# First MLP of an attention and two-MLP kernel: the leaky ReLU made whole on ScalarE and VectorE instead of as a ReLU and a linear product, with its output product three slots behind

## What was changed

ScalarE now copies h times 0.01 from PSUM into a new SBUF tile g1 (it takes the place of its ReLU), VectorE takes the maximum of h and g1 in place, and ScalarE rounds that to g1_hi in a second pass. The low half, g1 minus g1_hi, is now from SBUF alone and made by VectorE in some slots (12 of 16 in the first block, 6 of 16 later) and by GpSimd in the others. The linear product of each block is gone, and so are the matmuls that made its matrix, the load of the transposed weight, and the factor 0.99. The first MLP's output product is three slots behind (LAG1 is 3). A bank of h1 comes free after the maximum (g1_made); before, after the low half. Ahead of the loop and in the first iteration the weights' splits, now by quarters, are shared out to GpSimd's slots.

```diff
@@ -38,7 +38,22 @@
 SUB = TB // P
 RING = 4
 HBANKS = 2
-LAG1, LAG2 = 2, 3
+LAG1, LAG2 = 3, 3
+
+
+FIRST_LOW1_BY_DVE = (0, 1, 2, 3, 4, 5, 6, 7, 8, 10, 12, 15)
+LOW1_BY_DVE = (8, 9, 10, 11, 12, 15)
+
+
+SPLIT_W1I_SLOT = {0: 1, 2: 2, 5: 3}
+SPLIT_W2I_SLOT = {1: 0, 3: 1, 4: 2, 6: 3}
+SPLIT_W2O_SLOT = {8: 0, 9: 1, 10: 2, 11: 3}
+
+
+def low1_tiles(j, by_dve):
+
+    chosen = FIRST_LOW1_BY_DVE if isinstance(j, int) and j == 0 else LOW1_BY_DVE
+    return tuple(s for s in range(FC) if (s in chosen) == by_dve)
 QUARTERS = 4
...
@@ -168,6 +182,7 @@
         pT_lo = [sb(f"pT_lo{k}", TB, F32R) for k in range(KC)]
         x_hi, x_lo = sb("x_hi", TB, F32R), sb("x_lo", TB, F32R)
         x2_hi, x2_lo = sb("x2_hi", TB, F32R), sb("x2_lo", TB, F32R)
+        g1 = [stage[KC - 2][:, n * TB:(n + 1) * TB] for n in range(RING)]
         g1_hi = [sb(f"g1_hi{n}", TB, F32R) for n in range(RING)]
         g1_lo = [sb(f"g1_lo{n}", TB, F32R) for n in range(RING)]
         g2 = [stage[KC - 1][:, n * TB:(n + 1) * TB] for n in range(RING)]
...
@@ -232,6 +246,15 @@
             return {0: SUB, 1: 2}.get(a, 1) if isinstance(a, int) else 1
+        def low1(j, s):
+
+            by_dve = s in low1_tiles(j, True)
+            tiles = low1_tiles(j, by_dve)
+            made = g1_low_by_dve if by_dve else g1_low_by_pool
+            if isinstance(j, int) and j == 0:
+                return made, tiles.index(s) + 1
+            return made, len(low1_tiles(0, by_dve)) + (j - 1) * len(tiles) + tiles.index(s) + 1
+
         def by_pe(a):
             return isinstance(a, int) and a < BY_PE
...
@@ -367,19 +382,27 @@
                         last.then_inc(fold_done, 1)
                     source, width = out, width // 2
-            split_queries(0)
-            fold(FOLDED[0])
-            fold(FOLDED[1])
-            split_weight(W1O_RAW, w1o_hi, w1o_lo, w1o_loaded, w1o_hi_done, w1o_split)
-            split_queries(1)
-            for n in range(QUARTERS):
+            def split_weight(raw, hi, lo, loaded, hi_done, split, n):
+                ns = slice(n * FF // QUARTERS, (n + 1) * FF // QUARTERS)
+                pool.wait_ge(loaded, 16)
+                nc.gpsimd.tensor_copy(hi[:, ns], raw[:, ns]).then_inc(hi_done, 1)
+                pool.wait_ge(hi_done, n + 1)
+                nc.gpsimd.tensor_tensor(lo[:, ns], raw[:, ns], hi[:, ns].bitcast(F32),
+                                        ALU.subtract).then_inc(split, 1)
+
+            def split_w1_in(n):
                 ns = slice(n * FF // QUARTERS, (n + 1) * FF // QUARTERS)
                 pool.wait_ge(w1i_hi_done, n + 1)
                 nc.gpsimd.tensor_tensor(w1i_lo[:, ns], W1I_RAW[:, ns], w1i_hi[:, ns].bitcast(F32),
                                         ALU.subtract).then_inc(w1i_split, 1)
-            split_weight(W2I_RAW, w2i_hi, w2i_lo, w2i_loaded, w2i_hi_done, w2i_split)
-            split_queries(2)
-            split_weight(W2O_RAW, w2o_hi, w2o_lo, w2o_loaded, w2o_hi_done, w2o_split)
+
+            split_queries(0)
+            fold(FOLDED[0])
+            fold(FOLDED[1])
+            for n in range(QUARTERS):
+                split_weight(W1O_RAW, w1o_hi, w1o_lo, w1o_loaded, w1o_hi_done, w1o_split, n)
+            split_queries(1)
+            split_w1_in(0)
             def iteration(j, do):
                 for s in range(FC):
@@ -390,6 +413,22 @@
                                                 ALU.subtract).then_inc(pT_split, 1)
                     if do.second and s == 0:
                         split_queries(3)
+                    if do.mlp1 and s in low1_tiles(j, False):
+                        pool.wait_ge(g1_hi_done, j * FC + s + 1)
+                        nc.gpsimd.tensor_tensor(g1_lo[s % RING][:], g1[s % RING],
+                                                g1_hi[s % RING][:].bitcast(F32),
+                                                ALU.subtract).then_inc(g1_low_by_pool, 1)
+                    if do.first:
+                        if s in SPLIT_W1I_SLOT:
+                            split_w1_in(SPLIT_W1I_SLOT[s])
+                        if s in SPLIT_W2I_SLOT:
+                            split_weight(W2I_RAW, w2i_hi, w2i_lo, w2i_loaded, w2i_hi_done, w2i_split,
+                                         SPLIT_W2I_SLOT[s])
+                        if s == LAST_NORMALISE_SLOT + 1:
+                            split_queries(2)
+                        if s in SPLIT_W2O_SLOT:
+                            split_weight(W2O_RAW, w2o_hi, w2o_lo, w2o_loaded, w2o_hi_done, w2o_split,
+                                         SPLIT_W2O_SLOT[s])
                     if do.mlp2 and (do.mlp1 or s not in LAST_LOW_BY_DVE):
                         n = (j - 1) * FC + s
                         pool.wait_ge(g2_hi_done, n + 1)
...
@@ -454,8 +493,6 @@
             split_w1_in(0)
             for k in range(KC):
                 transposed_hi(0, k)
-            act.wait_ge(lin_ready, 1)
-            nc.scalar.activation(lin_hi[:], lin_sum, ACT.Copy, scale=LEAK / (1.0 - LEAK)).then_inc(lin_hi_done, 1)
             attended_hi(0)
             def iteration(j, do):
@@ -465,6 +502,13 @@
                     if not (isinstance(j, int) and n < RING):
                         act.wait_ge(g2_used, n - RING + 1)
                     nc.scalar.activation(g2_hi[s % RING][:], g2[s % RING], ACT.Copy).then_inc(g2_hi_done, 1)
+
+                def g1_high(s):
+                    n = j * FC + s
+                    act.wait_ge(g1_made, n + 1)
+                    if not (isinstance(j, int) and n < RING):
+                        act.wait_ge(g1_used, n - RING + 1)
+                    nc.scalar.activation(g1_hi[s % RING][:], g1[s % RING], ACT.Copy).then_inc(g1_hi_done, 1)
                 for s in range(FC):
                     at, _ = slots(do, s)
@@ -476,9 +520,11 @@
                     if do.mlp1:
                         n = j * FC + s
                         act.wait_ge(h1_ready, n + 1)
-                        if not (isinstance(j, int) and n < RING):
-                            act.wait_ge(g1_used, n - RING + 1)
-                        nc.scalar.activation(g1_hi[s % RING][:], h1[s % HBANKS], ACT.Relu).then_inc(g1_hi_done, 1)
+                        if s >= RING:
+                            act.wait_ge(*low1(j, s - RING))
+                        elif not (isinstance(j, int) and j == 0):
+                            act.wait_ge(*low1(j - 1, FC + s - RING))
+                        nc.scalar.activation(g1[s % RING], h1[s % HBANKS], ACT.Copy, scale=LEAK).then_inc(leak_done, 1)
                     if do.values and s == FC - 1:
                         attended_hi(j + 1)
                     if do.second and s == 0:
@@ -497,6 +543,8 @@
                                 act.wait_ge(g2_split, n - RING + 1)
                             nc.scalar.activation(g2[s % RING], h2_banks(do)[s % len(h2_banks(do))], ACT.Relu,
                                                  bias=0.5, scale=0.5).then_inc(ramp_done, 1)
+                    if do.mlp1:
+                        g1_high(s)
                     if do.first:
                         if s in FIRST_EXP:
                             exponentials(1, FIRST_EXP[s])
@@ -533,7 +581,7 @@
                     g2_high(FC - 1)
                 if do.mlp1:
                     act.wait_ge(g1_used, FC * (j + 1))
-                    nc.scalar.activation(x2_hi[:], sum1, ACT.Copy, scale=1.0 - LEAK).then_inc(x2_hi_done, 1)
+                    nc.scalar.activation(x2_hi[:], sum1, ACT.Copy).then_inc(x2_hi_done, 1)
             every_iteration(act, iteration)
...
@@ -650,10 +695,9 @@
                     at, block_at = slots(do, s)
                     if do.mlp1:
-                        dve.wait_ge(g1_hi_done, j * FC + s + 1)
-                        nc.vector.scalar_tensor_tensor(g1_lo[s % RING][:], h1[s % HBANKS], 0.0,
-                                                       g1_hi[s % RING][:].bitcast(F32),
-                                                       ALU.max, ALU.subtract).then_inc(g1_split, 1)
+                        dve.wait_ge(leak_done, j * FC + s + 1)
+                        nc.vector.tensor_tensor(g1[s % RING], h1[s % HBANKS], g1[s % RING],
+                                                ALU.max).then_inc(g1_made, 1)
                     if do.first:
                         if s in FIRST_EXP:
                             guard_sum(1, FIRST_EXP[s])
@@ -689,6 +733,10 @@
                                 above(s - 1)
                             if s - 2 in LAST_LOW_BY_DVE:
                                 low(s - 2)
+                    if do.mlp1 and s in low1_tiles(j, True):
+                        dve.wait_ge(g1_hi_done, j * FC + s + 1)
+                        nc.vector.tensor_tensor(g1_lo[s % RING][:], g1[s % RING], g1_hi[s % RING][:].bitcast(F32),
+                                                ALU.subtract).then_inc(g1_low_by_dve, 1)
                     if do.attend and not do.first:
                         if do.second and s == 1:
```

(58 more changed lines are left out.)

## What the kernel has to compute

```python
def _attn_ref(q, kv, w_sr):                      # q 1x12288x128, kv 1x384x32x128, w_sr 128x128
    kv_pool = kv.reshape(B, H // 4, 4, W // 4, 4, C).mean(axis=(2, 4))
    k = v = kv_pool.reshape(B, -1, C) @ w_sr     # 768 keys
    s = (1.0 / np.sqrt(C)) * (q @ k.transpose(0, 2, 1))
    s = s - s.max(-1, keepdims=True)
    a = np.exp(s)
    a /= a.sum(-1, keepdims=True) + 1e-09
    return a @ v

def _moe_ref(x, w_in, w_out):                    # w_in 128x2048, w_out 2048x128
    h = x @ w_in
    g = np.maximum(0.01 * h, h)
    return g @ w_out

def _moe2_ref(x, w_in, w_out):                   # the same sizes
    h = x @ w_in
    g = np.where(h >= 1, h, np.where(h <= -1, 0.0, (h + 1) ** 2 / 4.0))
    return g @ w_out

# output: _moe2_ref(_moe_ref(_attn_ref(q, kv, w_sr)))
```

## The kernel as it stood

| | |
|---|---|
| time, median of 3 runs | 1332.74 us |
| profiled execution, its own time | 1332.87 us |
| its span | 1331.1 us |
| granted TensorE clock, mean | 1.00 of full speed |
| TensorE (PE) busy | 1308.0 us, 98% of the span, 5804 matmuls |
| VectorE (DVE) busy | 1055.1 us, 79% |
| ScalarE (ACT) busy | 945.0 us, 71% |
| GpSimd (POOL) busy | 792.4 us, 60% |
| chain that ended last | PE 96%, DVE 2%, ACT 1% |
| 400 to 1100 us: busy | PE 700.00, DVE 561.12, ACT 510.94, POOL 428.07 us of 700 |

### Profiler output for the unedited kernel

How to read it: one execution, slowest core, us unless ns; L and a number is a source line. 1 busy time by engine, 2 the same in 40 slices (tenths; PEclk the granted TensorE clock), 3 DMA queues, 4 the chain that set the end, 5 groups by cost and what they waited for, 6 DMA issues and landing times.

```text
span 1331.1 us, 20388 instructions
## 1 busy us (share of the span) xinstructions
PE 1308.0 (98%) x5804; PEld 1065.5 (80%) x5804; DVE 1055.1 (79%) x1620; ACT 945.0 (71%) x1692; POOL 792.4 (60%) x562
## 2 busy tenths in 40 slices
PE   4999999999999999999999999999999999999998
PEld 4878888888888888888888888888888888888886
DVE  6688878878788787787787877878878788787777
ACT  2577867768677676686776777767768677676666
POOL 4627467376574664755747647467376574674646
PEclk9999999999999999999999999999999999999999
DMA  9011120220201202102012021020220211202000
GB/s 364 17 28 41 52 64 0 63 55 8 63 23 40 55 8 63 47 16 63 12 51 55 8 63 37 26 63 2 61 55 8 63 27 36 56 1 56 1 9 16
DMA packets 26568, 59.11 MB, mean 44 GB/s; under 512 B 6704, under 2 KB 6832, under 8 KB 25904
## 3 DMA queue, kind: packets, MB, share of 16 engines
q1 hardware_dynamic: 26256, 58.48, 15.9%
q10 hardware_dynamic: 288, 0.33, 0.1%
HBM read 17.89 MB, written 6.29 MB: 18 GB/s over the span
## 4 chain that ended last, share of the span: by engine, by line
PE 96%; DVE 2%; ACT 1%; issue 0%; DMA 0%; POOL 0%; POOLq 0%; SPq 0%
PE sums L723 14%; PE sums L719 14%; PE sums L720 14%; PE hidden L719 13%; PE hidden L723 13%; PE hidden L720 13%; PE attn L719 5%; PE attn L723 5%; PE attn L720 5%; DVE neg_max L544 0%; DMA stages<-kvT 0%; DVE probs L589 0%; DVE probs L600 0%; POOL probs L363 0%; ACT probs L414 0%
## 5 line engine op out<-in xcount | busy, mean ns | idle before, releaser
L396 POOL TENSOR_TENSOR g_lo<-stages,g_hi 128x512 fp32r<-128x512 f32 x382 | 523.3, 1370 | 488.2 <-ACT g_hi L467 486.4
L654 DVE SCALAR_TENSOR_TENSOR g_lo<-hidden,g_hi 128x512 fp32r<-128x512 f32 x384 | 262.0, 682 | 176.2 <-ACT g_hi L481 174.3
L481 ACT ACTIVATE g_hi<-hidden 128x512 fp32r<-128x512 f32 x384 | 230.0, 599 | 227.8 <-PE hidden L723 220.9
L623 DVE SCALAR_TENSOR_TENSOR stages<-stages 128x512 f32<-128x512 f32 x368 | 295.9, 804 | 22.2 <-ACT stages L498 20.7
L640 DVE TENSOR_TENSOR stages<-hidden,stages 128x512 f32<-128x512 f32 x384 | 265.4, 691 | 12.7
L498 ACT ACTIVATE stages<-hidden 128x512 f32<-128x512 f32 x368 | 221.4, 602 | 67.7 <-PE hidden L723 39.9
L467 ACT ACTIVATE g_hi<-stages 128x512 fp32r<-128x512 f32 x384 | 241.8, 630 | 22.6 <-DVE stages L640 22.4
L389 POOL TENSOR_TENSOR pT_lo<-stages,pT_hi 128x512 fp32r<-128x512 f32 x132 | 216.6, 1641 | 0.0
L719 PE MATMUL sums<-g_hi,w2o_lo 128*128 128x512 f32 x384 | 151.5, 394 | 1.1 <-ACT stages L475 1.1
L719 PE MATMUL hidden<-x_hi,w2i_lo 128*128 128x512 f32 x384 | 151.8, 395 | 0.6 <-DVE stages L640 0.6
L723 PE MATMUL sums<-g_lo,w2o_hi 128*128 128x512 f32 x384 | 151.7, 395 | 0.6 <-POOL g_lo L396 0.6
(11 more groups left out here) (115 smaller groups left out, 2058.1 us busy)
## 6 DMA issues: line engine op xcount, KB each, us to landing
stages<-stages SPq DMA_DIRECT2D x352, 96.0 KB, 2.1
outT<-stages SPq DMA_DIRECT2D x24, 256.0 KB, 2.0
q_raw<-qT SPq DMA_DIRECT2D x23, 256.0 KB, 2.7
stages<-kvT SPq DMA_DIRECT2D x11, 512.0 KB, 8.7
stages<-w_out SPq DMA_DIRECT2D x2, 1024.0 KB, 13.1
stages<-w_in SPq DMA_DIRECT2D x2, 1024.0 KB, 12.3
stages<-w_inT SPq DMA_DIRECT2D x1, 1024.0 KB, 10.0
stages<-kvT SPq DMA_DIRECT2D x2, 256.0 KB, 12.8
```

What stands on the lines that cost most here:

```text
L396: nc.gpsimd.tensor_tensor(g2_lo[s % RING][:], g2[s % RING], g2_hi[s % RING][:].bitcast(F32), ALU.subtract).then_inc(g2_split, 1)
L481: nc.scalar.activation(g1_hi[s % RING][:], h1[s % HBANKS], ACT.Relu).then_inc(g1_hi_done, 1)
L623: nc.vector.scalar_tensor_tensor(g2[s % RING], g2[s % RING], 1.0, g2[s % RING], ALU.min, ALU.mult).then_inc(bent_done, 1)
L654: nc.vector.scalar_tensor_tensor(g1_lo[s % RING][:], h1[s % HBANKS], 0.0, g1_hi[s % RING][:].bitcast(F32), ALU.max, ALU.subtract).then_inc ...
```

## On the chip

Change in run time: +16.9%.

The changed kernel takes 1557.37 us (median of 4 runs, 1555.57 to 1559.33) against 1332.72 us: a ratio of 1.1689 [1.1675, 1.1702], 224.6 us more. The forecast was 1322 us.

A forecast was written before the change was run, and what follows sets the result against it. TensorE, busy 98% of the span, was taken to bound the kernel. 1332.7 - 20.6 saved + 10 (7 at block ends, 3 around slots 7 to 9) gave about 1322 us, range 1309 to 1343.

The forecast's parts named there:

- The loop's linear product is worth 0.70 us a block, 16.8 us: On TensorE's path in each block, three matmuls of the linear product go: 0.70 us each block, 16.8 us over 24 blocks.
- The matmuls that prepare its matrix give 3.8 us: The 32 TensorE matmuls preparing the linear product's matrix were busy 3.8 us, and all of it was taken as saved.
- VectorE's new passes take 0.80 us, GpSimd's 1.37 us, all three engines stand at 85 to 90%, and most slots stay TensorE's: Added work off TensorE: ScalarE 242 us, VectorE 120, GpSimd 321; each near 85 to 90% of 1312 us, lag absorbed.
- One place is tight, the end of the block, by 0.3 us: At each block's last low half, VectorE's follows its slot 15 maximum and delays the last output product: 0.3 us, 7 total.
- The strongest way to slower: the passes stretch and lag by over 1.2 us a block, 1342 us: VectorE and GpSimd passes stretch, VectorE runs full, TensorE lags over 1.2 us a block: about 1342 us; slower given 0.24.
- the forecast 20.6 us: Saving on TensorE's path: 16.8 us from the loop's linear product plus 3.8 us from the preparing matmuls, leaving 1312 us.

## Review

### Why the prediction was wrong

**The main cause.** The forecast was 1322 us, a little faster; the kernel took 1557.4 us. The change sent 384 more passes to VectorE and GpSimd, 150 and 234, and these two engines shut each other out where a VectorE pass has both inputs in SBUF. VectorE's bend of the second MLP (min(ramp, 1) x ramp, both inputs in SBUF), which the change does not touch, went from 799 to 1179 ns. With nothing but its first operand moved to PSUM it took 680 ns, and the kernel 1418.9 us for 1557.4: 138 us of the loss. With VectorE's new low halves made from one input as well (the subtraction left out) it took 1406.7 us. So the exclusion in these passes cost 151 us.

In the timelines of both kernels, between 400 and 1200 us, a bend or low half of VectorE that began while GpSimd ran ended a steady 0.53 to 0.56 us (5th to 95th percentile) after GpSimd's pass, however early it had begun; GpSimd passes that began in such a pass took 1.61 us (before) and 1.70 us (changed) on average, and about 1.30 us alone. The Trainium skill, SBUF — State Buffer, section "Who interferes with whom", says that a VectorE instruction with two SBUF inputs contends with a GpSimd instruction that reads SBUF, and that one with at most one SBUF input does not, outside VectorE's two-port performance modes. The trace agrees on both: the maximum, with one input in PSUM, took 677 to 691 ns beside a busy GpSimd.

One pass with a single SBUF tensor did stretch: the multiplication of the probabilities by a factor per partition, 128x768 from SBUF to SBUF, which VectorE makes only around the first block. It took 0.62 us with GpSimd idle, at 61.96 us of the changed kernel, and 1.60 us where it began 0.10 us after a GpSimd pass. So two SBUF inputs are not the only case:

```profile
53.62 1.28 POOL L390 TENSOR_TENSOR w2i_lo<-stages,w2i_hi 128x512 fp32r<-128x512 f32 x1
53.72 1.60 DVE L648 TENSOR_SCALAR probs<-probs,inv_sum 128x768 f32<-128x768 f32 x1
```

**"The loop's linear product is worth 0.70 us a block, 16.8 us."** Right. Taken alone out of the kernel before it gave 16.1 us.

**"The matmuls that prepare its matrix give 3.8 us."** They gave nothing: the first block's x is ready at 41.25 us, where it was at 39.98 us. Before, they ran while TensorE would have waited for VectorE's probabilities in any case. Without them TensorE sits idle for 6.54 us, and the 24 transposes behind run at the lower clock. The first 16 of them in the changed kernel:

```profile
32.00 3.65 PE L791 MATMUL hidden<-ident,probs 128*128 128x128 f32 x16 [6.54 <-DVE probs L648]
```

The stretch of these transposes, the kernel before first and the changed one below (busy us and count of TensorE, its weight loads, VectorE, ScalarE and GpSimd, then the granted clock, DMA share and GB/s):

```profile
32.90:35.50 2.60, 2.55 (x24) 2.58 (x25) 1.25 (x3) 2.01 (x5) 2.28 (x2) 1.00 0.17 31
```

```profile
32.00:36.80 4.80, 4.80 (x25) 4.80 (x25) 2.56 (x4) 2.65 (x5) 0.98 (x1) 0.52 0.21 58
```

They start 0.95 us earlier and take 2.2 us longer, which is the 1.3 us by which x comes later. This is read from the traces; no run isolated it. From the ScalarE timelines, the kernel before first and the changed one below, x of block 0 and the first MLP's output of block 0:

```profile
39.98 0.60 ACT L432 ACTIVATE x_hi<-attn 128x512 fp32r<-128x512 f32 x1 [3.15 <-PE attn L723]
...
79.08 0.60 ACT L536 ACTIVATE x_hi<-sums 128x512 fp32r<-128x512 f32 x1 [0.47 <-PE sums L723]
```

```profile
41.25 0.60 ACT L471 ACTIVATE x_hi<-attn 128x512 fp32r<-128x512 f32 x1 [3.58 <-PE attn L770]
...
103.09 0.60 ACT L584 ACTIVATE x_hi<-sums 128x512 fp32r<-128x512 f32 x1 [2.30 <-PE sums L770]
```

The same rows hold a loss that the prediction did not have at all: block 0 takes 61.8 us and took 39.1. It runs without the second MLP, so TensorE has few products a slot, and each slot now goes from ScalarE to VectorE and back to ScalarE's own queue: in this block TensorE waited for VectorE's maximum five times, 7.4 us in all. Its clock was at 0.88 on average there (1.00 before), which is a part of the loss too. A wait of ScalarE's second pass for the maximum is

```profile
57.64 0.63 ACT L511 ACTIVATE g_hi<-stages 128x512 fp32r<-128x512 f32 x1 [3.33 <-DVE stages L699]
```

This too is read from the trace; no run isolated it.

**"VectorE's new passes take 0.80 us, GpSimd's 1.37 us, all three engines stand at 85 to 90%, and most slots stay TensorE's."** This step failed. It priced every pass at its mean before the change and summed engine by engine. The new passes took 1.05 and 1.50 us, and the old ones grew with them, since passes that exclude each other cannot be summed that way. The 799 ns of the bend before already were a mixture: 0.68 us where GpSimd was idle at its start (149 of 239) and 0.99 us where it was not (90). The prediction took that mean as a price that more work on GpSimd would leave alone. In the changed kernel 177 of 204 began while a GpSimd pass ran, and took 1.25 us. Half of the 16 slots of a block did stay at the time of TensorE's products, within 0.11 us; the others lost 0.3 to 4.5 us each.

**"One place is tight, the end of the block, by 0.3 us."** The place was right, the size and the culprit were not. Slot 15 lost 4.5 us a block against its products, and TensorE waited there 2.39 us for slot 14's low half from GpSimd, not for slot 15's from VectorE. From slot 7 on GpSimd has six low halves of the attention to make besides those of the MLPs, one or two a slot. Of the 15 passes that it began from slot 10 to slot 14's low half in the block of 606 to 668 us, 11 took 1.70 to 1.79 us and the others about 1.3. By that it fell some 5 us behind (an estimate, 11 passes of 0.45 us more), and TensorE meets the backlog in the drain, where it has nothing else to do. GpSimd's average of 75% over the span hid that it was busy 7.86 of the 8 us that counted (4.51 of 8 before).

**"The strongest way to slower: the passes stretch and lag by over 1.2 us a block, 1342 us."** It came near the mechanism, in that passes stretch with more work beside them, and priced it at an eighth of the loss of a block, 9.9 us. It had VectorE run full; the engine that ran full and held TensorE was GpSimd.

**Two effects that came with it.** TensorE's granted clock averaged 0.968 over the changed kernel's span of 1557.5 us and 0.993 with the bend from PSUM (1.00 before). (1 - 0.968) x 1557.5 is 50 us, (1 - 0.993) x 1417.1 is 10; so at most some 40 of the bend's 138 us, an estimate, were the clock, which fell to the lower level behind the waits. The Trainium skill, TensorE: Matmul & The Clock Gate, section "Terms", estimates such a penalty in the same way, as the time at the lower clock times the share that is missing. The trace shows less: the eight blocks in which the clock fell, to a mean of 0.95, took 64.4 us and the others 61.8, where (1 - 0.95) x 64.4 is 3.2 us. These 2.6 us, eight times, are 21 us of the 138; what the clock cost in the first and the last blocks is not separated from the waits there.

And ScalarE works through its queue in order: the attention's exponential stood behind the new second pass (g1 rounded to g1_hi), which waited for VectorE's maximum, and the next score product waited for the exponential. Moving it ahead of the second pass, in the kernel with the bend from PSUM, gave 39 us (1380.0 for 1418.9). The prediction had no term for this order.

**What is left.** Against 1312 us, the time before less the forecast 20.6 us, the changed kernel loses 245 us: 151 the exclusion (its clock in it), 39 the exponential, 23 the first block, 5 the preparing matmuls that gave nothing and the x that came 1.3 us later. Some 27 us are not isolated; with the bend from PSUM and the exponential ahead a block still takes 54.55 us, where TensorE's products alone need 53.00, 0.9 us of it in slot 3 (by the order of the slots behind the copy of the second MLP's sum, which was not tested) and 0.6 us in slot 15. The sum assumes that the parts add, which was not tried; they overlap a little in the first block, which took 60.0 us with the bend from PSUM and 59.3 us with the low halves from one input as well.

A rival was that ScalarE's wait for VectorE's maximum, 222 us in total and the longest row of waits, was the loss. It fell as the main cause. With the second pass and the low halves one slot later that wait shrank to 17 us, and the kernel still took 1523.9 us (one run). With the bend from PSUM, where order and waits are unchanged, 138 us went while 145 us of that wait stayed. What the wait does cost includes the 39 us of the exponential behind it. A run that moved all low halves to VectorE (1538.1 us, one run) decided nothing.

### What to carry to other kernels

Before work is moved onto VectorE or GpSimd, list the VectorE passes that take both inputs from SBUF and add their time to GpSimd's as if it were one engine; an operand left in PSUM takes a pass off that list. A multiplication by a factor per partition from SBUF to SBUF may belong on it too (0.62 us alone, 1.60 us behind a GpSimd pass). A mean of a pass that lies above its time alone is a sign of this, and it grows with the other engine's load. Look at busy shares in the few microseconds in which a pipeline drains, not over the span. Before work of TensorE is counted as saved, see whether TensorE waits at that place anyway, and at what clock it comes back. Put nothing that waits for another engine ahead of work that TensorE waits for.

### What the runs showed of the hardware

- A 128x512 VectorE pass with two SBUF inputs is not slowed in proportion: it took 0.69 us alone and ended about 0.55 us after the GpSimd pass that it met, up to 1.82 us in all.
- A reduce over groups of one element, from one SBUF input, took 676 ns beside the same GpSimd load under which the subtraction took 891 ns.
- Behind a wait of 2.4 us of TensorE at the end of a block the granted clock fell in 8 of 17 blocks (0.53 over 603.4 to 606.8 us) and in the others not (1.00 over 665 to 669 us); with the bend from PSUM, whose wait at that place was 0.8 us in the block read, it was 1.00 from 116 us to the end.
- With the 32 preparing matmuls gone, TensorE was idle for 6.54 us before the first transposes, at a granted clock of 0.50 over 26 to 32 us; the 24 transposes then took 4.8 us at 0.52, where they had taken 2.6 us at 1.00.
